# Fast-matmul MoE kernel on one core: where VectorE's x work and the weight splits of ScalarE and GpSimd stand in the order

### What is the reference?

```python
def _attn_ref(q, k, v, tau):                 # q, k, v: 1 x 6016 x 256
    qn = q / (np.linalg.norm(q, axis=1, keepdims=True) + 1e-06)
    kn = k / (np.linalg.norm(k, axis=1, keepdims=True) + 1e-06)
    s = kn.transpose(0, 2, 1) @ qn / tau     # 256 x 256
    s = s - s.max(-1, keepdims=True)
    a = np.exp(s)
    a /= a.sum(-1, keepdims=True) + 1e-09
    return (v @ a).astype(np.float32)

def _moe_ref(x, w_in, w_out):                # 256 -> 2048 -> 256
    h = x @ w_in
    relu6 = np.clip(h + 3.0, 0.0, 6.0)
    return ((h * relu6 / 6.0) @ w_out).astype(np.float32)

def _moe2_ref(x, w_in, w_out):
    h = np.maximum(x @ w_in, 0.0)
    return (h * h @ w_out).astype(np.float32)

# reference: _moe2_ref(_moe_ref(_attn_ref(q, k, v, tau)))
```

### What was edited?

While GpSimd has weights to work on (steps 0, 5 and 6, except group 0), VectorE does the first slot of x work behind `seed_u4` instead of ahead of it, and the second slot, and the split of C22's hidden tile, behind `add_22` instead of ahead of it. ScalarE's weight splits 2 and 4 to 7 of the first layer come one slot later, and split 3 two slots later. GpSimd does the low part of weight group 2 behind two more output weights, and that of 3 behind the next two. In the second layer it combines the next group's weights between the output weights and the low part, and not one group further ahead behind the low part.

```diff
--- before.py
+++ after.py
@@ -422,13 +422,13 @@
             combine_w1(1)
             split_wo1(0)
             split_wo1(1)
-            wi1_low(2)
             split_wo1(2)
             split_wo1(3)
+            wi1_low(2)
             combine_w1(2)
-            wi1_low(3)
             split_wo1(4)
             split_wo1(5)
+            wi1_low(3)
             wi1_low(4)
             split_wo1(6)
             split_wo1(7)
@@ -468,13 +468,12 @@
                                         ALU.subtract).then_inc(wo_lo_ready, 1)
 
             combine_w2(0)
-            combine_w2(1)
             for u in range(GROUPS):
                 for at_ in (2 * u, 2 * u + 1):
                     split_wo2(at_)
+                if u + 1 < GROUPS:
+                    combine_w2(u + 1)
                 wi_low(wu[u % 2], GROUPS + u, GROUPS - 2 + u + 1)
-                if u + 2 < GROUPS:
-                    combine_w2(u + 2)
 
         @block.tensor
         def _(pe):
@@ -804,10 +803,10 @@
                 if s == 0:
                     if k == 0:
                         read_fold(3)
-                    if k in (1, 2):
-                        split_wi1(k + 1)
-                    if 4 <= k < 8:
-                        split_wi1(k)
+                    if k == 2:
+                        split_wi1(2)
+                    if 4 <= k < 9:
+                        split_wi1(k - 1)
                 if 0 < s <= PAIRS:
                     if k == 0:
                         stage_y(s - 1, 0)
@@ -1080,24 +1079,33 @@
             for G in range(STEPS * GROUPS):
                 s = G // GROUPS
                 last = G % GROUPS == 0 and s > PAIRS
+                pool_busy = G > 0 and s in (0, MOVE, PAIRS)
                 if G > 0:
                     gate(C21, G - 1)
                     if G == 1:
                         split_gated(C12, 0)
                     gate(C22, G - 1)
                     split_gated(C21, G - 1)
-                aside(G, 0)
+                if not pool_busy:
+                    aside(G, 0)
                 seed_u4(G)
-                if G > 0:
+                if pool_busy:
+                    aside(G, 0)
+                elif G > 0:
                     split_gated(C22, G - 1)
-                aside(G, 1)
+                if not pool_busy:
+                    aside(G, 1)
                 if G == 0:
                     gate(C11, G)
                 add_22(G)
                 if G == 0:
                     split_gated(C11, G)
                 else:
+                    if pool_busy:
+                        split_gated(C22, G - 1)
                     gate(C11, G)
+                if pool_busy:
+                    aside(G, 1)
                 aside(G, 2)
                 if last:
                     turn_out(s - 1, 0, 0)
```

### Where does the old version spend its time?

One profiled execution on the slowest core, in us unless ns is written; L12 is line 12 of the kernel. 1 busy time (PEld: TensorE's weight loads), 2 busy tenths in 40 slices (PEclk: granted clock), 3 DMA queues, 4 the chain that ended last, 5 costly groups with the idle time before them and its releaser, 6 DMA issues.

```text
span 1036.1 us, 13634 instructions
## 1 busy us (share of the span) xinstructions
PE 1026.4 (99%) x4640; PEld 862.8 (83%) x4640; DVE 784.3 (76%) x1203; ACT 668.6 (65%) x1125; POOL 148.9 (14%) x173
## 2 busy tenths in 40 slices
PE   9999999999999999999999999999999999999997
PEld 8978788888888888888998878888888888888997
DVE  6888977877877877777877787777787787787765
ACT  7877666666766666666667666665665665565654
POOL 4579400000000000100166720000000000000000
PEclk9999999999999999999999999999999999999999
DMA  9821101000101101111012201011003003100101
GB/s 338 265 78 41 42 21 45 17 11 31 41 1 41 36 1 41 31 41 41 1 41 83 87 1 42 1 43 40 1 1 81 1 1 77 41 1 1 41 1 36
DMA packets 71718, 46.24 MB, mean 45 GB/s; under 512 B 51424, under 2 KB 60896, under 8 KB 71648
## 3 DMA queue, kind: packets, MB, share of 16 engines
q1 hardware_dynamic: 69792, 44.91, 14.6%
q10 hardware_dynamic: 1856, 0.46, 0.2%
HBM read 33.03 MB, written 12.32 MB: 44 GB/s over the span
## 4 chain that ended last, share of the span: by engine, by line
PE 96%; DVE 2%; ACT 1%; issue 1%; DMA 0%; POOL 0%; SPq 0%; DVEq 0%; ACTq 0%; POOLq 0%
PE acc L589 16%; PE acc L593 16%; PE acc L590 16%; PE bank_bc L566 8%; PE bank_bc L568 8%; PE bank_bc L567 8%; PE bank_a L567 4%; PE bank_a L568 4%; PE bank_a L566 4%; PE acc L521 4%; PE bank_e L568 2%; PE bank_e L566 2%; PE bank_e L567 2%; DVE gated_lo L1040 1%; DVE xr L899 0%
## 5 line engine op out<-in xcount | busy, mean ns | idle before, releaser
L1040 DVE TENSOR_TENSOR gated_lo<-gated,gated_hi 128x512 fp32r<-128x512 f32 (+1 forms) x384 | 270.5, 706 | 115.3 <-ACT gated_hi L798 114.8
L593 PE MATMUL acc<-gated_lo,wo_hi 128*128 128x512 f32 (+1 forms) x768 | 295.9, 385 | 0.6 <-DVE gated_lo L1040 0.6
L589 PE MATMUL acc<-gated_hi,wo_lo 128*128 128x512 f32 (+1 forms) x768 | 296.0, 385 | 0.0
L590 PE MATMUL acc<-gated_hi,wo_hi 128*128 128x512 f32 (+1 forms) x768 | 295.8, 385 | 0.0
L798 ACT ACTIVATE gated_hi<-gated 128x512 fp32r<-128x512 f32 (+1 forms) x384 | 236.1, 616 | 31.0 <-PE acc L593 26.9
L593 PEld LDWEIGHTS acc<-gated_lo,wo_hi 128*128 128x128 f32 x768 | 144.2, 188 | 28.4 <-DVE gated_lo L1040 1.4
L589 PEld LDWEIGHTS acc<-gated_hi,wo_lo 128*128 128x128 f32 x768 | 144.2, 188 | 27.3 <-ACT gated_hi L798 0.2
L590 PEld LDWEIGHTS acc<-gated_hi,wo_hi 128*128 128x128 f32 x768 | 144.2, 188 | 26.7
L566 PE MATMUL bank_bc<-xs_hi,wi_hi 128*128 128x512 f32 (+1 forms) x384 | 149.4, 389 | 1.8 <-DVE bank_bc L1052 1.2
L567 PE MATMUL bank_bc<-xs_lo,wi_hi 128*128 128x512 f32 (+1 forms) x384 | 148.0, 385 | 0.0
L568 PE MATMUL bank_bc<-xs_hi,wi_lo 128*128 128x512 f32 (+1 forms) x384 | 148.0, 385 | 0.0
(11 more groups left out here) (129 smaller groups left out, 1346.6 us busy)
## 6 DMA issues: line engine op xcount, KB each, us to landing
qk<-q_dram SPq DMA_DIRECT2D x23, 256.0 KB, 7.5
qk<-k_dram SPq DMA_DIRECT2D x23, 256.0 KB, 8.1
v_raw<-v_dram SPq DMA_DIRECT2D x40, 128.0 KB, 3.1
y_dram<-y_sb SPq DMA_DIRECT2D x10, 512.0 KB, 2.6
xr<-y_dram SPq DMA_DIRECT2D x10, 512.0 KB, 4.9
out_dram<-out_sb SPq DMA_DIRECT2D x40, 128.0 KB, 2.8
w_in_raw<-w_in_dram SPq DMA_DIRECT2D x4, 512.0 KB, 5.8
w_out_raw<-w_out_dram SPq DMA_DIRECT2D x1, 2048.0 KB, 8.2
```

Of the source, the lines that this page charges most:

```text
L589: nc.tensor.matmul(to, wo_lo[:, f, cols], gated_hi[:, tile, 0:n], start=(upper and g == 0), stop=False)
L590: nc.tensor.matmul(to, wo_hi[:, f, cols], gated_hi[:, tile, 0:n], start=False, stop=False)
L593: mm = nc.tensor.matmul(to, wo_hi[:, f, cols], gated_lo[:, tile, 0:n], start=False, stop=(not upper and g == GROUPS - 1))
L1040: nc.vector.tensor_tensor(gated_lo[:, tile, 0:n], gated[:, tile, 0:n], gated_hi[:, tile, 0:n].bitcast(F32), ALU.subtract) \
```

### What were the times without the change?

| what | before |
|---|---|
| time, median of 3 runs | 1038.38 us (1037.38 to 1039.3) |
| the profiled execution, its own time | 1037.87 us |
| its span in the profile | 1036.1 us |
| TensorE (PE) busy | 1026.4 us (99%) |
| VectorE (DVE) busy | 784.3 us (76%) |
| ScalarE (ACT) busy | 668.6 us (65%) |
| GpSimd (POOL) busy | 148.9 us (14%) |
| granted TensorE clock | 0.999 of full speed |
| chain that ended last, by engine | PE 96%, DVE 2%, ACT 1%, issue 1% |

### What happened to the run time?

Change in run time: +0.55%.

The changed kernel is slower: 1044.55 us median (1043.28 to 1046.37, 6 runs) against 1038.85 us (6 runs of the kernel before beside them). The ratio is 1.0055, 95% interval 1.0041 to 1.0069. The profiled spans are 1043.0 and 1036.1 us, 6.9 us apart where the medians are 5.7 us apart, so the two traces hold the difference.

A forecast was written before the change was run, and what follows sets the result against it. The prediction took TensorE to bound the kernel, with only its waits while GpSimd works to be won. Its terms, 2.2 + 0.8 - 0.6 = 2.4 us, gave 1036.0 us, range 1034.3 to 1038.7.

The forecast's parts named there:

- TensorE is the bound, and only its gaps can be won: Whole kernel: TensorE heads 96% of the chain that ended last; only its waits while GpSimd works can be won.
- 3.8 and 1.2 us of gaps: TensorE's gaps in the first step's groups after its first, and in step 6; 5.0 us in all.
- some 5 us of gaps to be won: TensorE's gaps in the first step and step 6, 5.0 us in all; none worth counting between.
- GpSimd gets its next weights while it splits the output weights, instead of waiting some 3 us: Second layer: GpSimd's wait of some 3 us for its next weights is covered by output weight splits; no separate term.
- 2.2 us from VectorE's earlier sums: First step and step 6: both sums start earlier on VectorE, covering most of 3.0 us of gaps; 2.2 us won.
- less 0.6 for its later gates: VectorE idles about 0.9 us between the sums, so later gates and seeds give 0.6 us back.
- 3.0 us of gaps at the sums: The part of TensorE's 5.0 us of gaps that lies at VectorE's sums; the new order should cover most.
- the 1.7 of the second group: Second group: 1.7 us of gaps behind ScalarE's ramps and the 0.63 us wait for gated_lo.
- The 9.4 us for which VectorE was said to be busy of 10.2: VectorE's busy time per group, 9.4 us of 10.2, given as why its idle stretch would partly cost later.
- 0.8 us from ScalarE's weight split leaving the second group of the first step: Second group: ScalarE's 0.96 us weight split leaves the stretch before it, which may win half the 1.7 us; 0.8 us.
- the sum of 2.4 us: Forecast gain for the whole kernel: 2.2 + 0.8 - 0.6 us.
- The other side, slower because VectorE idles between the sums (1041 us): VectorE becomes the limit in twelve or so groups with x work, 0.3 us each: 1041 us; chance of slower 0.08.

### Why the prediction missed

The forecast was 1036.0 us, 2.4 us faster; the change made the kernel 5.7 us slower. The main cause of the loss is the place of GpSimd's weight combination in the second layer. The change put it behind two splits of output weights, and their load is the last that SyncE issues after each turn of GpSimd's loop. GpSimd waited for it 32.1 us in six waits (up to 9.1), where it had waited 19.6 us for input weights and 3.3 us for output weights. The waits of GpSimd in steps 5 and 6 for loads, first before and then after (us in total, times, longest us):

```profile
POOL wu L451 <- DMA wu<-w_in_dram: 19.6, 6, 3.4
POOL wo_hi L465 <- DMA wo_raw<-w_out_dram: 3.3, 2, 2.8
```

```profile
POOL wo_hi L465 <- DMA wo_raw<-w_out_dram: 32.1, 6, 9.1
```

ScalarE, which takes its list in order, waited 14.7 us at its weight splits, up to 6.05 us at one, where it had not waited before. These splits stand in front of the ramps (ScalarE's first operation on a hidden tile) and the high parts that TensorE needed, and TensorE stood still 2.69 us once. The third, fourth and fifth groups of step 6 (50 to 52) lost 7.2 us, and the whole span grew by 6.9 us. With that one part of the change alone the kernel took 1045.48 us (ratio 1.0073, 1.0058 to 1.0088); with it put back, and all the rest of the change in place, 1037.7 us (ratio 0.9997, 0.9985 to 1.0009); with the whole change in place and the output weights' load issued first, 1037.66 us (ratio 0.9989, 0.9980 to 0.9999).

Point by point:

- **TensorE is the bound, and only its gaps can be won: right.** The pace of 0.227 us for a matmul of 512 columns and of 10.20 us for a group hold in every undisturbed stretch, before and after. The prediction read 3.8 and 1.2 us of gaps in the first step and in step 6; measured by groups over that pace they are 4.1 and 1.7 us. But some 5 us of gaps to be won say nothing of how much a new wait can add; 7.2 us came in three groups that had had no gap at all.
- **"GpSimd gets its next weights while it splits the output weights, instead of waiting some 3 us": this step failed, and it decided the outcome.** The prediction took the wait of some 3 us for the input weights as a cost that the new order hides, and gave it no term in its sum and no price on the other side. But both loads are issued only when the low part of the group has ended, one behind the other. Putting the output weights first swapped the wait (3.1 to 3.4 us) for one for the load behind it, 4.0 us at best, and 9.07 and 6.66 us where the queue had two loads of x or two stores of y between them. And the wait had a reader that the prediction did not follow: ScalarE's split needs the combined weights, which in the turn ahead of the long stop came 11.4 us after the low part's end instead of 5.9.

The longest of these turns, in the chain that ended last of the kernel after (start us, us, what):

```profile
545.77 2.80 POOL wi_lo L402 x3
548.59 0.37 SPq L293
...
549.51 0.47 SPq L276
...
550.54 7.04 DMA wo_raw<-w_out_dram
557.63 0.42 POOL wo_hi L465
```

L293 loads the input weights, L276 the next x. Both stand ahead of the load that GpSimd is waiting for: it was issued 2.0 us after the low part had ended and then took 7.0 us to land, against 3.0 to 3.2 us in the turns where only the input weights were ahead of it.

- **2.2 us from VectorE's earlier sums, less 0.6 for its later gates (its multiplications of the hidden tiles): right in direction, too large.** Some 1.4 us came and 0.7 went back. The prediction counted 3.0 us of gaps at the sums and took 2.2 of them without saying why; its 3.0 and the 1.7 of the second group also make 4.7, not its 5.0. VectorE's order alone made the kernel 0.1% faster (1037.31 us, ratio 0.9990, 0.9981 to 1.0000). In its trace the first step gains 0.4 us and step 6 gains 1.0 us, but step 5, which had next to no gaps, loses 0.7: four of its groups, narrow ones with 448 columns a matmul, take 9.30 us instead of 9.12 to 9.25. The pay-back was foreseen; that it would appear where nothing was to be won was not. The 9.4 us for which VectorE was said to be busy of 10.2 is no constant: in the first step's groups after its first the trace has 7.2 to 10.1 us. In the kernel after, the waits for the first sum fell from 1.2 to 0.2 us and those for ScalarE's seed rose from 0.2 to 1.2.
- **0.8 us from ScalarE's weight split leaving the second group of the first step: 0.5 came, and was lost again two groups later.** That group (group 1) shrank from 12.06 to 11.53 us. But the change also moved GpSimd's low parts in the first layer; that of weight group 3 now ends later, and SyncE holds back the next load of v until then. The issue of that load, before and after:

```profile
81.80 5.26 SPq L269 DMA_DIRECT2D v_raw<-v_dram  x8
```

```profile
87.52 5.25 SPq L269 DMA_DIRECT2D v_raw<-v_dram  x8
```

VectorE's transpose in group 3 then waited 2.04 us for it, ahead of the second sum:

```profile
95.28 0.71 DVE L871 STREAM_TRANSPOSE xr<-v_raw 128x512 f32<-128x512 f32 x1 [2.04 <-DMA v_raw<-v_dram]
95.91 0.65 DVE L1058 TENSOR_TENSOR h<-bank_bc,p_sb 128x512 f32<-128x512 f32 x1
```

Group 3 took 11.22 us, where with VectorE's order alone it took 10.20. All three profiled kernels with the new order of the first layer's weight work show this wait (2.0 to 2.1 us), and none of the three without it does. So even without the main loss the sum of 2.4 us was too large: with GpSimd's second layer put back and every other part of the change in place, the ratio of 0.9997 leaves no gain clear of noise.

- **The other side, slower because VectorE idles between the sums (1041 us): the wrong mechanism.** The kernel with VectorE's order alone took 1037.31 us, and not 1041.

That ScalarE did not pass its waiting weight split is the lever in all this. It sat idle for 6.05 us ahead of the split, until 587.14 us, and the two ramps behind it then ran with no idle time in front of them, at 588.00 and 588.57 us. The second of them reads h, which VectorE had written by 582.45 us (timeline of VectorE, the kernel after):

```profile
581.76 0.69 DVE L1058 TENSOR_TENSOR h<-bank_bc,p_sb 128x512 f32<-128x512 f32 x1 [1.24 <-PE bank_bc L567]
```

The Trainium skill (Perfetto Trace Analysis, section "Tensor Engine Instruction (MATMUL, LD_WEIGHTS)") states that ACT, DVE and GPSIMD are strict FIFO, while TensorE's queue can pull weight loads ahead of matmuls. For ScalarE the trace agrees with it.

### What carries over to other kernels?

When work is moved behind a load, look up where the queue issues that load and what it waits for first: a wait of 3 us behind which two loads are issued one after the other is not 3 us to be won. Then follow every reader of the work that is now later, also those on engines with much idle time; an engine with 64% busy time stopped the one with 99%, since it takes its list in order. If the order of use must change, change the order of the loads with it: here that made the difference between 1044.55 and 1037.66 us (ratios to the kernel before of 1.0055 and 0.9989).

### What did the runs show of the hardware?

**A stop of TensorE of 2.69 us cost more than its length.** In the kernel after, it was followed by matmuls at nearly twice the distance. Busy times of five stretches of the kernel after (stretch, its length, then PE, PEld, DVE, ACT and POOL, each with its count, the granted clock, the DMA share and GB/s):

```profile
580.00:590.00 10.00, 7.31 (x33) 5.75 (x32) 3.27 (x6) 3.74 (x7) 6.80 (x11) 1.00 0.16 44
590.00:594.00 4.00, 4.00 (x10) 2.89 (x11) 3.02 (x5) 2.04 (x5) 0.48 (x1) 0.57 0.45 131
594.00:604.00 10.00, 10.00 (x45) 8.08 (x44) 7.85 (x11) 6.60 (x11) 9.76 (x13) 1.00 0.08 26
```

```profile
589.85:590.20 0.35, 0.35 (x2) 0.29 (x2) 0.35 (x1) 0.35 (x1) 0.00 (x0) 1.00 0.00 0
591.20:592.00 0.80, 0.80 (x3) 0.63 (x2) 0.80 (x2) 0.19 (x1) 0.00 (x0) 0.50 0.88 210
```

The granted clock was 1.00 through the stop and for the first matmuls behind it. It was 0.57 over the stretch of 4 us, 0.50 within it, which is the lower of its two levels (1.2 GHz), and then 1.00 again. From 590.58 to 594.05 us eight distances between matmuls took 3.47 us, against 1.82 at 0.227 us each: some 1.7 of the 4.8 us that group 52 lost are the clock's, and 2.9 the stop's. The kernel with GpSimd's new second layer alone shows the same behind its stop of 3.36 us; the shorter stops in the groups of the six profiled kernels, 0.93 us and less, show none of it.

**VectorE's operations with two operands in SBUF stretch while GpSimd works.** From the kernel before, step 6:

```profile
596.98 1.24 DVE L899 TENSOR_TENSOR xr<-xr 128x512 f32<-128x512 f32 x1
598.14 0.69 DVE L1052 TENSOR_TENSOR bank_bc<-bank_bc,p_sb 128x512 f32<-128x512 f32 x1
...
601.69 0.68 DVE L914 TENSOR_TENSOR xs_lo<-xr,xs_hi 128x512 fp32r<-128x512 f32 x1
```

The subtraction took 1.24 us beside a busy GpSimd, and an operation of the same size and with both inputs in SBUF took 0.68 us once GpSimd was done (601.4 us). Over the whole trace of the kernel before, the subtraction of L899 (128x512) took 0.72 to 1.24 us, median 1.23, in the 7 cases that lay beside a busy GpSimd for over 80% of their time, and 0.68 to 0.69 us in the 31 cases beside an idle one. The sum with an input in PSUM (L1052) took 0.69 us with GpSimd busy. The Trainium skill (SBUF — State Buffer, section "Who interferes with whom") states that a DVE instruction with two SBUF inputs contends with a GpSimd instruction that reads SBUF, and that one with at most one such input, outside the 2-port perf modes, does not; these rows agree.
